# Attention: each unit's preparation laid out over three steps, the first unit-2 work moved behind the first scores

## The diff under test

GpSimd squares unit 1 no longer, ScalarE does. In ScalarE's opening, unit 2's logarithm of the norm and its three decays, and unit 3's first logarithm, go from ahead of the loop into steps 0 and 1; chunk 0 is evacuated directly after its own rotation, ahead of unit 1's rotation. TensorE does no sums for unit 2 ahead of step 0 save the first angle sum. In the loop the preparation of unit w, which spread over steps far ahead (the logarithm up to two units), lies in three steps: in k == 0 the log of the tangent, the norm's log, and the first two angle sums; in k == 1 the last angle sum, the first two log sums and their decays, and the next unit's first logarithm; in k == 2 the last log sum and decay and the rotation. VectorE's rotation of q is split in two calls. TensorE's matmuls that only keep it occupied ahead of the loop go from 44 to 18. The other operations are as many as before, but for the absolute values named below. Shown cut:

```diff
-            square(1)
             square(2)
             rotate_k(0)
             rotate_k(1)
-            square(3)
             for n in range(NT):
                 k, w = phase(n)
-                if k == 2 and w + 2 < NU:
-                    square(w + 2)
+                if n == 1:
+                    square(3)
+                if k == 1 and n and w + 1 < NU:
+                    square(w + 1)
...
             for n in range(NT):
                 k, w = phase(n)
-                if k == 1 and w < NU:
+                if k == 2 and w < NU:
                     decay_rows(w)
                     if w + 3 < NU:
                         load_decay(w + 3)
-                if k == 2 and w + 1 < NU:
-                    logr_rows(w + 1)
                 if n + 4 < NT:
                     load_qk(n + 4)
                 if n + 2 < NT:
                     load_v(n + 2)
+                if k == 0 and w < NU:
+                    logr_rows(w)
                 if n % NC == NC - 1:
...
             log_tan(0)
             log_re(1)
             log_norm(0)
+            square(1)
             log_tan(1)
+            log_of(2)
             decays(0)
             log_norm(1)
-            log_re(2)
+            inverse_of(2)
             decays(1)
             decays(2)
-            log_tan(2)
-            carry_exp(1)
             act.preload_act_table_set(TRIG)
             act.wait_ge(cdone, 8)
             angle(0)
             angle(1)
             angle(2)
-            absolute(0, slice(0, 1))
+            absolute(0)
             rotation(0)
-            absolute(1, slice(0, 2))
+            for u in range(4):
+                evacuate(0, u)
+            absolute(1)
             rotation(1)
             act.preload_act_table_set(LOG_EXP)
-            log_norm(2)
-            evacuate(0, 0)
-            evacuate(0, 1)
-            evacuate(0, 2)
-            decays(UC)
-            evacuate(0, 3)
-            decays(UC + 1)
-            decays(UC + 2)
-            log_re(3)
+            log_tan(2)
+            carry_exp(1)
...
             for n in range(NT):
                 k, w = phase(n)
-                more = n + 1 < NT
-                if k == 0:
+                s = START[w] if w < NU else NT
+                if n == 0:
+                    evacuate_three(1)
+                    log_norm(2)
+                    evacuate_last(1)
+                    log_re(3)
+                    columns(0)
+                elif n == 1:
+                    decays(s)
+                    result(0)
+                    decays(s + 1)
+                    evacuate_three(2)
+                    decays(s + 2)
+                    evacuate_last(2)
+                    carry_exp(2)
+                    absolute(2)
+                    act.preload_act_table_set(TRIG)
+                    columns(1)
+                    rotation(2)
+                elif k == 0:
+                    if n == 2:
+                        result(1)
+                        angle(3)
+                        act.preload_act_table_set(LOG_EXP)
                     if w < NU:
-                        decays(START[w])
-                    if w + 2 < NU:
-                        log_re(w + 2)
-                    if n:
+                        log_tan(w)
+                    if n > 2:
                         result(n - 1)
+                    evacuate_three(n + 1)
                     if w < NU:
-                        decays(START[w] + 1)
+                        log_norm(w)
+                    evacuate_last(n + 1)
+                    columns(n)
+                elif k == 1:
                     if w + 1 < NU:
-                        log_tan(w + 1)
-                if k == 1:
-                    if n and w + 1 < NU:
-                        log_norm(w + 1)
-                    if n:
-                        result(n - 1)
+                        log_re(w + 1)
+                    result(n - 1)
+                    evacuate_three(n + 1)
+                    if w < NU:
+                        decays(s)
+                    evacuate_last(n + 1)
+                    if w < NU:
+                        decays(s + 1)
+                    columns(n)
                     if w < NU:
                         carry_exp(w)
-                        absolute(w, slice(0, 2))
-                if k == 2:
+                        absolute(w)
+                else:
                     if w < NU:
-                        absolute(w, slice(2, UC))
+                        decays(s + 2)
+                        act.preload_act_table_set(TRIG)
+                    result(n - 1)
+                    evacuate_three(n + 1)
+                    if w < NU:
                         rotation(w)
-                    if n:
-                        result(n - 1)
+                    evacuate_last(n + 1)
                     if w + 1 < NU:
                         angle(w + 1)
+                    columns(n)
+                    if w + 1 < NU:
                         act.preload_act_table_set(LOG_EXP)
-                if more:
-                    for u in range(3):
-                        evacuate(n + 1, u)
-                if k == 0 and w < NU:
-                    decays(START[w] + 2)
-                if n == 0:
-                    log_re(4)
-                if n == 1:
-                    log_norm(3)
-                if more:
-                    evacuate(n + 1, 3)
-                if n == 0:
-                    log_tan(3)
-                if k == 1 and w < NU:
-                    act.preload_act_table_set(TRIG)
-                columns(n)
             result(NT - 1)
...
-            def rotate_q(n):
+            def decay_q(n):
                 par, (w, r) = n % 2, place(n)
                 q_c = qk_t[par][:, 0]
                 dve.wait_ge(qk_in[par], 16 * (n // 2 + 1))
                 dve.wait_ge(e_ok, n + 1)
                 dve.tensor_tensor(q_c, q_c, decay[w % 2][:, r, 0], ALU.mult).then_inc(qe_ok, 1)
+
+            def turn_q(n):
+                par, (w, r) = n % 2, place(n)
+                q_c = qk_t[par][:, 0]
                 if n >= 2:
                     dve.wait_ge(qk_tr, 4 * n - 5)
                 dve.wait_ge(qe_ok, n + 1)
...
             tangent(0)
             lowest(0)
             log_mag(0)
+            highest(0)
             tangent(1)
-            highest(0)
             log_ratio(0)
             lowest(1)
             log_mag(1)
             highest(1)
+            decay_q(0)
             log_ratio(1)
             tangent(2)
+            decay_q(1)
+            lowest(2)
             wrap(0)
-            rotate_q(0)
-            wrap(1)
-            wrap(2)
-            carry(1)
-            rotate_q(1)
-            log_mag(2)
-            lowest(2)
-            carry_turned(1)
-            log_ratio(2)
-            highest(2)
-            tangent(3)
-            wrap(UC)
+            turn_q(0)
+            for n in range(1, UC + 1):
+                wrap(n)
             for n in range(NT):
                 k, w = phase(n)
+                s = START[w] if w < NU else NT
                 mask(n)
-                if k == 0:
+                if n == 0:
+                    wrap(4)
+                    turn_q(1)
+                    log_mag(2)
+                    carry(1)
+                    wrap(5)
+                    rotate_q(2)
+                    log_ratio(2)
+                    carry_turned(1)
+                    advance(0)
+                elif n == 1:
+                    tangent(3)
+                    advance(1)
+                    highest(2)
+                    lowest(3)
+                    decay_q(3)
+                    carry(2)
+                elif k == 0:
+                    if n + 1 < NT:
+                        turn_q(n + 1)
+                    if w < NU:
+                        log_mag(w)
+                    if w - 1 < NU:
+                        carry_turned(w - 1)
+                    if n % NC < CK:
+                        advance(n)
+                    if w < NU:
+                        wrap(s)
+                    rotate_q(n + 2)
+                    if w < NU:
+                        wrap(s + 1)
+                        log_ratio(w)
+                elif k == 1:
+                    if w < NU:
+                        wrap(s + 2)
+                    if w + 1 < NU:
+                        tangent(w + 1)
+                    if n % NC < CK:
+                        advance(n)
+                    rotate_q(n + 2)
+                    if w < NU:
+                        highest(w)
+                else:
                     if w + 1 < NU:
                         lowest(w + 1)
-                if k == 1 and w < NU:
-                    wrap(START[w] + 1)
-                if k == 2:
+                    if n % NC < CK:
+                        advance(n)
+                    if n + 2 < NT:
+                        decay_q(n + 2)
                     if w < NU:
-                        carry_turned(w)
```

(135 more changed lines are left out.)

## The program it belongs to

```python
mag = np.sqrt(a_re * a_re + a_im * a_im)              # (4, 8, 768, 48)
scale = np.minimum(mag, 0.999) / (mag + 1e-06)
a_re_n, a_im_n = (a_re * scale, a_im * scale)
for t in range(S):
    new_re = ar * S_re - ai * S_im                    # complex decay, per batch, head and row of the state
    new_im = ar * S_im + ai * S_re
    kv = np.einsum('bhd,bhe->bhde', k[:, :, t], v[:, :, t])
    S_re, S_im = (new_re + kv, new_im)
    y[:, :, t] = np.einsum('bhd,bhde->bhe', q[:, :, t], S_re)
x = _moe_ref(x=y_as_rows, **moe_kwargs)
return _moe2_ref(x=x, **moe2_kwargs)
```

## Baseline

| what | value |
|---|---|
| median of 3 runs | 925.97 us |
| the profiled execution's own time | 927.3 us |
| its span in the profile | 925.6 us |
| busy over the span: TensorE, VectorE, ScalarE, GpSimd | 845.9, 598.4, 527.6, 156.2 us |
| TensorE's scores of step 0 begin (all but the first matmul) | 54.37 us |
| last result of attention is copied out (begins) | 290.5 us |
| mean granted TensorE clock over the span | 0.959 of full speed |

### Its profile

One profiled execution on the slowest core, in us unless ns is written; L12 is line 12 of the kernel. 1 busy time (PEld: TensorE's weight loads), 2 busy tenths in 40 slices (PEclk: granted clock), 3 DMA queues, 4 the chain that ended last, 5 costly groups with the idle time before them and its releaser, 6 DMA issues. The chain is left out here.

```text
span 925.6 us, 15173 instructions
## 1 busy us (share of the span) xinstructions
PE 845.9 (91%) x5835; PEld 786.2 (85%) x5835; DVE 598.4 (65%) x865; ACT 527.6 (57%) x810; POOL 156.2 (17%) x166
## 2 busy tenths in 40 slices
PE   6487999999997749999995999999999999999998
PEld 5255877778786549999995899999999999999998
DVE  4658989989772756886871666655555555555553
ACT  6557777877553404555541566565565555555554
POOL 3224325434340012323231000000000000000000
PEclk9678999999998879999997999999999999999999
DMA  4320352232312325667632120000100000000000
GB/s 163 128 78 26 104 180 79 80 101 79 112 54 98 134 82 193 255 224 262 246 108 86 52 77 27 26 27 1 35 18 27 27 26 26 26 27 1 26 1 26
DMA packets 27238, 77.36 MB, mean 84 GB/s; under 512 B 3624, under 2 KB 16224, under 8 KB 25120
## 3 DMA queue, kind: packets, MB, share of 16 engines
q1 hardware_dynamic: 24864, 69.33, 21.7%
q0 software_dynamic: 2304, 7.08, 2.2%
HBM read 63.71 MB, written 12.59 MB: 82 GB/s over the span
## 5 line engine op out<-in xcount | busy, mean ns | idle before, releaser
L1645 DVE SCALAR_TENSOR_TENSOR tb<-tb,ps_ffn 128x384 f32<-128x384 f32 x128 | 65.2, 550 | 112.0 <-ACT tb L1594 112.0
L1673 PE MATMUL ps_ffn<-x_hi,w_ffn_hi 128*128 128x384 f32 x384 | 131.4, 342 | 4.4 <-DVE tb L1645 3.0
L1673 PE MATMUL ps_ffn<-w_ffn_hi,g_hi 128*128 128x384 f32 x384 | 132.0, 344 | 0.8 <-DVE g_lo L1653 0.8
L1675 PE MATMUL ps_ffn<-x_hi,w_ffn_lo 128*128 128x384 f32 x384 | 130.1, 339 | 0.0
L1674 PE MATMUL ps_ffn<-x_lo,w_ffn_hi 128*128 128x384 f32 x384 | 130.1, 339 | 0.0
L1675 PE MATMUL ps_ffn<-w_ffn_hi,g_lo 128*128 128x384 f32 x384 | 129.6, 338 | 0.0
L1674 PE MATMUL ps_ffn<-w_ffn_lo,g_hi 128*128 128x384 f32 x384 | 129.6, 337 | 0.0
L1590 ACT ACTIVATE tb<-tb 128x768 f32<-128x768 f32 x64 | 54.2, 846 | 90.7 <-DVE tb L1639 90.7
L1653 DVE TENSOR_TENSOR g_lo<-tb,g_hi 128x768 fp32r<-128x768 f32 x64 | 61.3, 958 | 58.4 <-ACT g_hi L1601 58.4
L1601 ACT ACTIVATE g_hi<-tb 128x768 fp32r<-128x768 f32 x64 | 54.2, 846 | 69.4 <-DVE tb L1645 69.4
L1673 PEld LDWEIGHTS ps_ffn<-x_hi,w_ffn_hi 128*128 128x128 f32 x384 | 72.5, 189 | 7.7 <-DVE tb L1645 5.4
(11 more groups left out here) (216 smaller groups left out, 1856.1 us busy)
## 6 DMA issues: line engine op xcount, KB each, us to landing
w_raw<-w_in SPq DMA_DIRECT2D x16, 1536.0 KB, 6.3
qk<-qk_in SPq DMA_DIRECT2D x24, 384.0 KB, 3.2
v<-v_in SPq DMA_DIRECT2D x24, 192.0 KB, 3.2
x_all<-x_sb SPq DMA_DIRECT2D x4, 1152.0 KB, 4.8
xg<-x_all SPq DMA_DIRECT2D x24, 192.0 KB, 2.7
out<-ob SPq DMA_DIRECT2D x24, 192.0 KB, 1.9
re<-a_re_in SPq DMA_DIRECT2D x7, 576.0 KB, 3.7
im<-a_im_in SPq DMA_DIRECT2D x7, 576.0 KB, 3.9
```

The costliest lines, as they stand in the source:

```text
L1645: dve.scalar_tensor_tensor(t[:, f], t[:, f], 1.0, psH[j % 2][:, f], ALU.subtract, ALU.mult)\
L1673: pe.matmul(out_ap, l_hi, r_hi, start=start, stop=False)
L1675: return pe.matmul(out_ap, l_lo, r_hi, start=False, stop=stop)
```

## On the chip

The edit hardly moved the run time (-0.42%).

| | median | runs | spread |
|---|---|---|---|
| before, beside the change | 928.8 us | 12 | 922.99 to 930.42 |
| after | 924.63 us | 12 | 918.09 to 926.47 |

The ratio is 0.9958, 95% interval 0.9939 to 0.9976: 0.4% faster, where 2.5% were forecast. The profiled execution took 926.47 us, the longest of the 12; its span is 924.7 us.

What follows compares the result with a forecast made beforehand. Attention, the first 291 us, passes its gain to the kernel; TensorE bounds its loop, a ScalarE, VectorE and GpSimd chain its opening. Step 2's scores 25 us earlier, less 2 us: 926 - 23 = 903 us, between 894 and 913.

Steps and rivals of the forecast that it cites:

- the angles, the first scores and step 2's scores come earlier: Opening: angles some 5 us earlier, at about 19; scores near 31, some 23 us earlier; step 2's scores at 58.
- The 25 us of the sum: Opening up to step 2: its scores start at 58 us in place of 82.66, 25 us earlier.
- about 9 us: Opening before the change: time from angle to the end of chunk 0's transposes, used to put the scores near 31.
- for shorter look-ahead in the loop and a lower TensorE clock in the opening: Loop and opening: 2 us taken off the 25 us gain, the opening's clock being lower with less filler.
- I expect little from the new order in the loop: Attention's steady loop: TensorE busy 28.5 of 30 us, no work taken from it, so little gain; no size given.
- The way to the other side: Loop: VectorE's long k == 0 step or ScalarE's table loads delay TensorE 1.6 us in 18 steps; 932 us; slower 0.04.

## Looking back

### Why the prediction was wrong

The change made the kernel 4.2 us faster (924.63 against 928.8 us, 0.4%); 903 us was forecast, 23 us less than before, and a change within 0.5% was given a chance of 0.03. The main cause of so small a gain is in attention's loop: the opening won 24.6 us, and the steps behind it lost 22.6, most of it because TensorE's clock now falls to half once in every three steps (8.6 us), and because VectorE makes two results in the very step that waits for them (7.8 us).

ScalarE copies y out of PSUM once a step, and the stretches below run from one such copy to another. They are read from one traced execution of each kernel. In these two the whole difference is 0.9 us and not 4.2, since the traced execution after the change is the longest of its 12.

**That the angles, the first scores and step 2's scores come earlier: right.** Forecast were angles at about 19 us, scores of step 0 at 31 and of step 2 at 58. The trace has 20.03, 31.97 and 58.03, where it had 24.20, 54.37 and 82.66. The 25 us of the sum were 24.6. One reading on the way was short: "about 9 us" from the angle to the end of chunk 0's transposes before the change is true of three of their four groups; the fourth began only at 42.76 us, and waited for ScalarE's copy.

**That only 2 us of it are lost again "for shorter look-ahead in the loop and a lower TensorE clock in the opening": this term failed.** It measured 22.6 us, 6.6 in step 2, 14.55 in steps 3 to 17, 1.5 behind that. Another 1.1 us went behind attention and was not followed up. The term named the clock, but only for the opening, and there it was not lower: its mean was 0.91 in the first 30 us and 0.84 from there to the copy of y of step 2, where it had been 0.89 and 0.78. It named the look-ahead, but with a size that no row bore out.

The 14.55 us of steps 3 to 17 (164.42 against 149.87 us) come apart like this:

- The clock, 8.6 us. After the change it is at half for 27.5 us of this stretch, where it was full before. TensorE does the same 1307 matmuls in both and is busy 154.8 us with them in place of 141.8. With five matmuls added whose results nobody reads, in each of the five steps 5, 8, 11, 14 and 17 (every third step, in which a new unit's preparation begins), and no wait or order of the rest changed, the clock stayed full and 7.66 us came back, although those matmuls themselves cost 0.98 (measured in a kernel whose clock was full without them). Step by step: 2.83 us in each of steps 8 and 14, and 0.63, 0.40 and 1.93 in steps 5, 11 and 17, in which the kernel with the added matmuls took 11.14 us.
- Two late results, 7.8 us. In steps 5, 11 and 17 TensorE waits for q of the next chunk, which VectorE multiplies behind the mask, and then for the copy of the carried decays, which VectorE makes behind the pass `log_mag` (with q moved ahead, in step 5: 1.36 us of waiting for ScalarE and 1.62 us of work). At full clock, the q moved ahead of the mask brought a step from 11.14 to 10.43 us, and the copy moved ahead of the pass to 8.53: 2.61 us, three times.
- The new order itself, a gain of 1.9 us. With both results moved ahead the stretch took 150.80 us with one fall of the clock in it (2.82 us), so 147.98 without, against 149.87 before the change. This is worked out and not a run by itself. "I expect little from the new order in the loop" was right only of the order without its late results and falls of the clock.

Together 8.6 + 7.8 - 1.9 = 14.5 us. The shares hold in this order, the clock put right first: a fall of the clock and a late result partly cover each other, so in another order the two would share the sum otherwise. With the two moves alone and no added matmuls the kernel took 910.78 us, 0.9806 of before.

**What in the new order makes the clock fall is not shown.** That added matmuls prevent it is: in all eight runs of the two kernels that differ from the changed one only by them, the mean clock over the span was 0.965 to 0.970. Idle time by itself doesn't explain it: in steps 3 to 17 TensorE was idle 8.1 us before the change and 9.6 after it; with q moved ahead alone it was idle 10.1 us and the clock stayed full, and with both results moved ahead it was idle 4.5 us and the clock fell once. It also differs between executions of the changed kernel: the fastest of the 12, 918.09 us, has a mean clock of 0.963 over its span, the other eleven 0.950 to 0.956.

**Step 2, 6.6 us: not taken apart by a run of its own.** TensorE waits 1.05 us for the copy of y and 2.50 us for chunk 3's q there; the rotation for it stands at the end of step 1, behind unit 2's decays. The clock is at half for 7 us from 65.25 on, towards the end of the second wait. With 15 added matmuls in this step too, the clock stayed full in it and the time from y of step 1 to y of step 2 fell from 14.76 to 13.16 us, so at least 1.6 us of it is the clock.

**The way to the other side** was put as 1.6 us lost in each of 18 steps through VectorE's long step or ScalarE's tables. Its price was near the truth: about 1.0 us in each of steps 3 to 17. Its mechanism was half right, VectorE's long step, and the clock was not in it. It was the reading that should have moved the middle of the range: with TensorE busy 28.5 of 30 us in the loop, 1.5 us were left to win there, and much to lose for work that was placed later than it had been.

### What to carry to other kernels

A gain in the opening is safe only if the steady loop is left as it was: where an engine is busy for 95% of the loop, go through each result that now is made later, and ask whether the engine waits for it. Ask also what the engine that makes the result has to wait for first. Read the granted clock beside the busy share, in short stretches; one fall of the clock cost 2.8 us in a step whose two waits come to 0.7 us. To tell a clock loss from a wait, fill the waits with work that nobody reads and run once; it shows in one run what reordering would mix up, if the filler is shorter than the wait.

### What was not expected of the hardware

- The clock isn't settled by the work and waits just ahead of it. Step 8 with waits of 0.32 and 0.38 us lost the clock in the changed kernel (12.37 us) and kept it with VectorE's q moved ahead of the mask (9.54 us). With the copy of the carried decays moved ahead too, step 8 lost it (12.37 us) and step 14 of the same execution kept it (9.55 us). A single wait of 1.79 us in the loop left it at full. What ahead of that decides it stays open. The page "TensorE: Matmul & The Clock Gate" of the Trainium skill, section "What's actually happening", says of a kernel's start that the number of matmuls at the low clock differs from run to run of the same kernel. Here it is a place within a run that differs.
- With 90 matmuls more, 21.6 us of TensorE's time, the kernel was 4.3 us faster than the changed one.
- Busy time rose with the loss: for the same 1307 matmuls of steps 3 to 17 TensorE was busy 154.8 of 164.4 us after the change and 141.8 of 149.9 before, since matmuls at half clock count as busy for longer.
- VectorE's multiply of 128x384 takes 0.55 us alone and 1.16 to 1.40 us where GpSimd multiplies beside it: the two for q of the next chunk took 2.45 us together in step 5, and 1.02 us where GpSimd stood still. The Trainium skill, page "SBUF — State Buffer", section "SBUF: two separate sides", says that VectorE with two inputs in SBUF and GpSimd, where it reads SBUF, take one pair of ports in turns, each for a whole instruction. The trace agrees: in step 5 each of the two VectorE instructions is longer by 0.6 to 0.8 us, and GpSimd's beside them take 1.0 to 1.3 us.
